# Scaled maxima and thresholds of two neighbouring score tiles made by one two-column VectorE operation each

**Profiler page.** The page is one execution under the profiler, slowest core; times in us unless marked ns, Lnnn a source line. Parts: engine busy times, 40 slices in busy tenths (PEclk is TensorE's granted clock), DMA queues, the critical chain, the costliest instruction groups (busy, mean ns, idle before and its releaser), DMA issues.

```text
span 1264.7 us, 23792 instructions
## 1 busy us (share of the span) xinstructions
PE 1179.8 (93%) x8132; PEld 1049.2 (83%) x8132; DVE 909.6 (72%) x1997; ACT 746.7 (59%) x1579; POOL 678.8 (54%) x714
## 2 busy tenths in 40 slices
PE   4666899999999999999999999999979999998998
PEld 3555789999799899889999979999767888887886
DVE  7999999999899998998999989500661553334500
ACT  5877777776788777778776667622014343433342
POOL 3766766544556545455554444422115776676833
PEclk9877899999999999999999999999969999998999
DMA  5221212311331320231131131051335135554100
GB/s 135 79 79 50 74 24 58 104 33 25 79 91 29 99 62 26 55 92 43 48 100 32 25 90 53 5 192 59 118 111 184 66 129 180 177 178 162 39 10 12
DMA packets 151284, 101.44 MB, mean 80 GB/s; under 512 B 81597, under 2 KB 130749, under 8 KB 151168
## 3 DMA queue, kind: packets, MB, share of 16 engines
q1 hardware_dynamic: 143664, 83.71, 22.8%
q0 software_dynamic: 4000, 11.28, 2.5%
q10 hardware_dynamic: 3504, 4.93, 1.1%
HBM read 90.46 MB, written 11.27 MB: 80 GB/s over the span
## 4 chain that ended last, share of the span: by engine, by line
PE 84%; DVE 12%; issue 1%; ACT 1%; POOL 0%; DMA 0%; POOLq 0%; SPq 0%; DVEq 0%; ACTq 0%
PE mB L1295 23%; PE mB L1308 15%; PE sB L1519 7%; PE mB L1519 7%; PE oB L1372 6%; PE sB L1347 6%; PE tB L1407 5%; DVE top L850 5%; DVE work L862 4%; PE mB L1524 3%; PE sB L1524 3%; PE tB L1559 2%; PE oB L1392 1%; PE mB L1318 1%; PE tB L1249 1%
## 5 line engine op out<-in xcount | busy, mean ns | idle before, releaser
L850 DVE MAX8 top<-work 128x8 f32<-128x576 f32 x432 | 304.2, 746 | 0.0
L662 POOL TENSOR_TENSOR score<-score,under 128x576 f32<-128x576 f32 x144 | 185.3, 1287 | 155.1 <-ACT under L1124 152.7
L1295 PE MATMUL mB<-x_hi,w_hi 128*128 128x256 f32 (+1 forms) x768 | 235.9, 307 | 4.7 <-POOL x_lo L703 2.4
L1295 PE MATMUL mB<-x_lo,w_hi 128*128 128x256 f32 (+1 forms) x768 | 228.4, 297 | 0.0
L1295 PE MATMUL mB<-x_hi,w_lo 128*128 128x256 f32 (+1 forms) x768 | 228.3, 297 | 0.0
L862 DVE MATCH_REPLACE8 work<-top,work 128x576 f32<-128x576 f32 x288 | 211.8, 743 | 0.0
L1308 PE MATMUL mB<-hT,wo 128*128 128x256 f32 (+1 forms) x768 | 195.2, 406 | 0.0
L1308 PEld LDWEIGHTS mB<-hT,wo 128*128 128x128 f32 x768 | 142.0, 190 | 35.1
L895 DVE CAST e_hi<-e_raw 128x4096 fp32r<-128x4096 f32 x16 | 48.1, 3004 | 161.3 <-SPq L635 115.8
L1295 PEld LDWEIGHTS mB<-x_hi,w_hi 128*128 128x128 f32 x768 | 146.9, 191 | 5.2 <-issue 2.6
L1295 PEld LDWEIGHTS mB<-x_lo,w_hi 128*128 128x128 f32 x768 | 147.1, 192 | 0.0
(11 more groups left out here) (179 smaller groups left out, 2415.7 us busy)
## 6 DMA issues: line engine op xcount, KB each, us to landing
e_raw<-in_moe_w_dram SPq DMA_DIRECT2D x16, 2048.0 KB, 12.2
wo<-in_moe_w_out_dram SPq DMA_DIRECT2D x32, 768.0 KB, 4.8
vsb<-in_v_dram SPq DMA_DIRECT2D x64, 128.0 KB, 2.5
qraw<-in_q_dram SPq DMA_DIRECT2D x63, 64.0 KB, 2.1
kraw<-in_k_dram SPq DMA_DIRECT2D x31, 128.0 KB, 2.5
rows_dram<-yrow ACTq DMA_DIRECT2D x15, 256.0 KB, 2.0
hT<-in_moe_w_a_dram SPq DMA_DIRECT2D x12, 256.0 KB, 3.1
hT<-in_moe_w_b_dram SPq DMA_DIRECT2D x12, 256.0 KB, 2.9
```

What stands on the lines that cost most here:

```text
L662: pool.tensor_tensor(score[:, m % RING, 0:S], score[:, m % RING, 0:S], under[:, :], ALU.subtract).then_inc(masked, 1)
L850: ins = dve.max(best8, src)
L1295: ins = pe.matmul(bank[:, 0:size], ww[:, w, kk, at], x[:, kk, 0:size], start=n == 0, stop=n == 3 * KD - 1)
```

**Old kernel.**

| what | value |
| --- | --- |
| time, median of 3 (lowest to highest) | 1265.59 us (1263.29 to 1266.29) |
| the profiled execution's own time | 1266.61 us |
| its span | 1264.7 us |
| TensorE matmul busy | 1179.8 us, 93% of the span |
| VectorE busy | 909.6 us, 72% |
| ScalarE busy | 746.7 us, 59% |
| GpSimd busy | 678.8 us, 54% |
| `negm`, 144 operations on VectorE | 20.1 us, mean 140 ns |
| `edge`, 144 operations on VectorE | 19.5 us, mean 144 ns |

**Reference program.**

```python
# q, k, v: (4, 8, 576, 64)
scores = (1.0 / np.sqrt(64)) * np.matmul(q, k.transpose(0, 1, 3, 2))
kth = np.partition(scores, -32, axis=-1)[..., -32:-32 + 1]
scores = np.where(scores >= kth, scores, -1e9)
scores = scores - np.max(scores, axis=-1, keepdims=True)
attn = np.exp(scores)
attn = attn / (np.sum(attn, axis=-1, keepdims=True) + 1e-09)
x = np.matmul(attn, v)            # -> rows of (2304, 512)
...
x = (x @ w_a) * (x @ w_b) @ w_out # (2304, 512), d_ff 1536
...                               # then 8 experts, top 1, 512 -> 1024 -> 512
```

**Change tried.** For a pair of tiles the two single-column `negm` operations, which stood each between a tile's first `max` and its first `match_replace`, become one operation on two columns, after both `match_replace` of the first round. The two `edge` operations at the end of the fourth round become one of two columns, after both `max`. The semaphores `top_ready` and `edge_ready` now rise by one for each pair, and ScalarE's wait for the threshold of tile n asks for n // 2 + 1.

```diff
@@ search(g, m, i), in take()
                     dve.wait_ge(steps, base + 2 * i + 1)
-                    if i == 0:
-                        dve.tensor_scalar(negm[:, r:r + 1], top[:, u, 0:1], -SCALE, None, ALU.mult
-                                          ).then_inc(top_ready, 1)
-                    if 8 * (i + 1) == TOP_K:
-                        dve.tensor_scalar(edge[:, r:r + 1], top[:, u, TOP_K - 1:TOP_K], STEEP, None, ALU.mult
-                                          ).then_inc(edge_ready, 1)
-                    else:
+                    if 8 * (i + 1) < TOP_K:
                         dve.match_replace(work[:, u, :], best8, src, GONE).then_inc(steps, 1)
@@ batch(g), after find() and take() of both tiles of a pair
+                            r = s % RING
+                            if i == 0:
+                                dve.tensor_scalar(negm[:, r:r + 2], top[:, :, 0], -SCALE, None, ALU.mult
+                                                  ).then_inc(top_ready, 1)
+                            if 8 * (i + 1) == TOP_K:
+                                dve.tensor_scalar(edge[:, r:r + 2], top[:, :, TOP_K - 1], STEEP, None, ALU.mult
+                                                  ).then_inc(edge_ready, 1)
@@ ScalarE, before the Relu of tile n
-                        act.wait_ge(edge_ready, n + 1)
+                        act.wait_ge(edge_ready, n // 2 + 1)
```

**After the run.** Slower: a run takes 0.71% more time than it did.

The changed kernel takes 1274.71 us (median of 6 runs, 1271.22 to 1276.60), the kernel before in the same comparison 1265.49 us (6 runs, 1262.78 to 1268.09). The ratio is 1.0071, with a 95% interval of 1.0048 to 1.0093: 9 us slower, where 1 us faster was forecast. In a second comparison the ratio was 1.0070 (1.0049 to 1.0090).

A forecast was written before the change was run, and what follows sets the result against it. VectorE was taken to bound the early attention stage, TensorE the later; 12 early pairs saving 0.05 to 0.12 us each give 0.6 to 1.4 us, taken as 1.0 us: 1264.6 us, range 1261.3 to 1267.6 us.

The forecast's parts named there:

- What bounds the kernel: Attention stage: VectorE bounds about the first 123 us, some 12 of 72 pairs; TensorE later, so later savings move nothing.
- What a pair saves: VectorE, per early pair: one negm fewer saves about 0.05 us, joined edges nothing to about 0.07 us; together 0.05 to 0.12 us.
- The later threshold of the even tile: ScalarE's early wait: the even tile's edge comes about 0.1 us later; counted as nothing, since ScalarE still finishes ahead of VectorE's need.
- The strongest way to a slower time: Later edge reaches TensorE in all 72 pairs: 7 us less the saving, 1271.5 us; slower by over 0.3% had chance 0.07.
- The range of 1261.3 to 1267.6 us: Whole kernel: span given around the forecast 1264.6 us, with chance 0.83 for a time within 0.3% of before.

**Why the prediction was wrong.**

**The main cause.** A `tensor_scalar` of VectorE on two columns waits for the GpSimd instruction that is running; one on a single column does not. Joining two single-column operations made every one of the 144 joint ones open to such waits. In a trace of the changed kernel 42 of them took 0.2 to 1.2 us, and by 300 us 21 of those had added 10.7 us to VectorE's queue. VectorE sets the pace in the first 260 us (in the kernel before it was busy 160.95 us of the 162 from 100 to 262 us). At 296 us it began the search of the 53rd tile 10.0 us later than before. Of that, 4.1 us reached ScalarE's copies of the scores, an operation which both kernels have once per tile, and the span grew by 4.7 us. The proof is in two opposite runs. With the four operations in their new places and single-column again, most of the loss was gone (ratio to the kernel before 1.0005, interval 0.9991 to 1.0018). With everything in the old place and only the width raised from one column to two, it was 1.0076 (1.0055 to 1.0096), against 1.0071 for the change. In all these runs both operands lay in SBUF, so what an operand elsewhere would do is not shown.

The Trainium skill has this rule in the page "SBUF — State Buffer", section "Who interferes with whom": VectorE's second pair of SBUF ports is also GpSimd's only pair, `tensor_scalar` can enter a mode that takes both, and the one that comes later is blocked until the other ends. The traces agree with the blocking: the held operations end 0.01 to 0.04 us after the GpSimd instruction. Its page "VectorE: DVE Perf Modes", section "Mode 2×_2P — use both read ports for one tensor", gives the conditions, source and destination in SBUF and outermost non-unit dimensions that are both even, or both odd and equal; a pair of columns meets them, and in these traces a single column behaves as one that doesn't. That it is the ports which hold the operation comes from the page; the runs here show the waiting and what ends it.

**Step by step.**

- What bounds the kernel: VectorE sets the pace early, TensorE later, and only some 12 of 72 pairs count. That the early stretch alone counts held, though it is longer: ScalarE's copy of a tile's scores came 2.9 us later than before at the 29th tile (14 pairs) and 4.1 us later at the 49th (24 pairs). After that the delay stayed at 4.1 us to the end of the attention, though 21 more negm and edge operations were held up from 300 us on.
- What a pair saves: 0.05 to 0.12 us, as one operation less for the maxima and between nothing and 0.07 us for the thresholds. **This is the step that failed.** It took for granted that a joint operation holds the engine as long as one of the two singles. Held up, the joint negm held the engine for 0.65 to 0.66 us in five early pairs in a row, and for up to 1.1 us in others. The prediction's terms had no such wait.
- Even unhindered a pair would have saved nothing, so the same step was wrong for the thresholds too. The second early pair took 10.01 us, against 9.96 us before, with an edge of 0.20 us and a negm of 0.15 us. The joint negm costs the engine 0.07 us where two singles cost 0.11 us. But from the start of the last two maxima to the next maximum an undisturbed pair takes 1.59 us against 1.52 us: the first of the two single thresholds ran under the tail of the maximum before, and the joint one started only 0.10 us after that maximum had ended. The joint threshold thus costs 0.07 us, where it was to save up to 0.07 us.
- The later threshold of the even tile counts nothing. Within what could be timed this held: with single columns in the late places the ratio was 1.0005, though the medians are 2.3 us apart. The strongest way to a slower time was said to be this threshold, at 0.1 us in each of 72 pairs, less the saving, 1271.5 us (with these terms it adds up to 1271.8 us). That this lies close to the 1274.71 us measured is luck: slower came by another way.
- The range of 1261.3 to 1267.6 us covered the noise of the runs and a small saving. It had no room for a new wait.

**What could have been seen.** The trace of before had the same collision in it. Beside negm and edge VectorE has a third small `tensor_scalar`, `rec`, one step of the reciprocal of the row sums; the RECIPROCAL behind it is the other. Of its 80 operations 64 are on two columns. By tile, kernel before:

```profile
L831 DVE TENSOR_SCALAR rec<-den x80: 142/170/2567, 39.1 to 821.1; 128x2 f32<-128x2 f32 x64, 128x1 f32<-128x1 f32 x16
L834 DVE RECIPROCAL rec<-rec x80: 163/166/168, 39.3 to 821.2; 128x2 f32<-128x2 f32 x64, 128x1 f32<-128x1 f32 x16
```

The 80 took 384 ns on average, next to 140 ns for a negm; the 64 on two columns took 443 ns, and none of the 16 on one column over 154 ns. Between 104 and 115 us two of them took 0.46 us while GpSimd ran. The second of the two, VectorE and then GpSimd, kernel before:

```profile
114.55 0.46 DVE L831 TENSOR_SCALAR rec<-den 128x2 f32<-128x2 f32 x1
115.04 0.17 DVE L834 RECIPROCAL rec<-rec 128x2 f32<-128x2 f32 x1
```

```profile
113.69 1.29 POOL L662 TENSOR_TENSOR score<-score,under 128x576 f32<-128x576 f32 x1 [1.47 <-ACT under L1124]
114.93 1.28 POOL L736 TENSOR_TENSOR w_lo<-hT,w_hi 128x512 fp32r<-128x512 f32 x1
```

All 35 small operations of over 0.2 us in that trace were `rec` on two columns, and each ended 0.02 to 0.04 us after a GpSimd instruction. Of the 288 single-column negm and edge operations, 138 lay wholly inside one and were not held. I read that mean and took it for ordinary.

**Why 9 us and not a fixed number.** At the end of the attention the score copies of the first trace of the change came 4.1 us later than before, and its span was 4.7 us longer. In a second trace they came 6.8 us later and the span was 7.2 us longer; with the two columns alone they came 8.4 us later. The lag goes with the waiting: by 300 us the held negm and edge operations had added 10.7, 12.5 and 16.3 us in these three. With edge joined alone they had added 3.6 us and with negm alone 8.1 us, and the copies came 1.4 and 1.3 us late, no later than with four single columns in the late places (no operation held, 1.7 us). How often a joint operation meets GpSimd depends on how the two fall against each other, and each hold moves the next. Joining negm alone cost 0.16% (interval from -0.01% to 0.32%) and edge alone 0.22% (0.11% to 0.34%), together less than the 0.71% of both, though the sum of their intervals, 0.10% to 0.66%, reaches into that of both, 0.48% to 0.93%. Why they add up that way is open, and so is how much of the difference between single runs is due to TensorE's clock: the granted clock between 80 and 160 us was 0.72 to 0.81 in the seven traces and didn't follow the loss.

**What to carry to other kernels.**

Before joining small VectorE operations, look at what shape the joint one has and what GpSimd does at that time: in this kernel a second column turned a fixed 0.14 us of a `tensor_scalar` into 0.15 to 1.2 us. A mean that is two or three times that of its like in the same profile is a sign of waits inside the instruction; look at shortest, median and longest, and at what another engine finishes at the same moment, since such a wait stands nowhere as idle time. And what an operation costs its engine is start to next start, with its own wait included: a short one that runs under the tail of its neighbour may cost less than the joint one that can't.

**What the runs showed of the hardware.**

- The wait isn't recorded as idle: it lies inside the record of the held instruction, so VectorE looked busier (920.3 us against 909.6) with 144 fewer instructions.
- Whether the operation waits depends on when it comes. In the first trace of the change 72 two-column `tensor_scalar` operations began inside a GpSimd instruction that had over 0.2 us left. Of these 65 were held; the other 7 had begun all but together with it, within 0.02 us of its start, and took at most 0.17 us.
- Two columns alone don't bring the wait; it depends on the operation. The RECIPROCAL on two columns, from SBUF to SBUF, lay wholly inside a GpSimd instruction 19 times in the trace of before and 15 times in the first trace of the change, and never took over 0.17 us.
- A hold lasts to the end. Undisturbed, the joint operation took 0.15 to 0.17 us, one column 0.13 to 0.16 us; held, it ended with the GpSimd instruction, 0.01 to 0.04 us behind, whether that was a subtraction of 128x512 (1.27 us) or of 128x576 (1.28 us).
- The MAX8 and MATCH_REPLACE8 beside them read 576 columns of SBUF, the second writes as many, and they show no such waits: with the change 170 and 231 of them began inside a GpSimd instruction with over 0.2 us left, and the longest took 0.76 and 0.75 us, next to means of 0.75 and 0.74 us.
- The collisions lock into a rhythm: from 92 to 136 us the joint negm took 0.73 to 0.75 us in five pairs on end, each time ending with the same of GpSimd's subtractions.
